# Carry's products on VectorE, a reordered third chunk, tiles of 112 slots, single-pass slot products and constant matmuls around the experts

## The chip, the core and the metric

The kernel runs on one core of a Trainium2 chip. Its time is device microseconds of one execution. TensorE (PE) multiplies matrices, VectorE (DVE), ScalarE (ACT) and GpSimd (POOL) work on vectors, and SyncE (SP) issues most of the transfers. TensorE's clock has two levels, 1.2 and 2.4 GHz; the profile gives the granted clock as a share of the higher one. The profile's PEld is TensorE's load of the stationary operand ("weights"), which overlaps the products.

## The reference

Three stages follow one another. The first is a linear recurrence with complex decays over 768 steps, for 4 x 8 heads of 48 dimensions:

```python
scale = np.minimum(mag, 0.999) / (mag + 1e-06)
a_re_n, a_im_n = (a_re * scale, a_im * scale)
for t in range(S):
    new_re = ar * S_re - ai * S_im
    new_im = ar * S_im + ai * S_re
    kv = np.einsum('bhd,bhe->bhde', k[:, :, t], v[:, :, t])
    S_re, S_im = (new_re + kv, new_im)
    y[:, :, t] = np.einsum('bhd,bhde->bhe', q[:, :, t], S_re)
```

The second takes its 3072 tokens of 384 numbers and sends those with x @ w_skip > 0 to one of eight experts, the one with the largest logit (1500 tokens with the inputs of seed 0, between 175 and 217 for an expert):

```python
h = np.maximum(xc[mask] @ w1[e], 0.0)
y[mask] = gate_w[mask, None] * (h @ w2[e])
out[do_compute] = xc + y
```

The third is a feed-forward layer, h = x @ w_in (2048 wide), g = h * tanh(softplus(h)), g @ w_out.

## The kernel before

**Attention (L45 to L850).** The sequence is cut into 24 chunks of 128 tokens (NT, six for each of four batch entries). Logarithms and angles of the decays are made for units of up to three chunks (`w`, nine units); `phase(n)` says where chunk n stands in its unit (k = 0, 1, 2) and which unit is being prepared. For each chunk TensorE's `step(n)` makes the scores (L753), turns back the last chunk's result (`back`, L737), adds up logarithms or angles for a later unit (`log_sums`, L691, `angle_sums`, L710 and L711), forms k-v products for the state (L776), transposes the next chunk's q and k (`turn`, L730), and multiplies att with v and q with the state (L800, L803). VectorE masks the scores (`mask`, L569), rounds the angles (`wrap`, L543 and L545, whose th_frac the next angle sum waits for), rotates q (`rotate_q`: L551, L560, L561), makes the logarithms (`log_mag`, `log_ratio`) and the state (`add_kv`, L583, `carry_on`, L594). GpSimd rotates k (L190, L191). ScalarE evacuates the transposes (`evacuate`, L373) and the result (`columns`, L381) and does all transcendental functions, with a table load where it changes between logarithms and sines.

From chunk to chunk the state is multiplied by a factor per head and dimension. `carry(w)` makes these factors for unit w on GpSimd: from rows that SyncE gathers (g_rows), three products of 2 or 3 partitions x 384 (L199, L203). TensorE transposes them (`carry_turn`, L717), ahead of the scores of the first chunk of a unit, and `carry_on` uses them. The order of work on each engine is written out by hand, chunk by chunk, with own branches for n = 0, 1, 2 and 3. Each engine works its list in order, so an instruction that waits holds all behind it.

**Check (L862 on).** A short block tests with two reductions on VectorE, one product on TensorE and a flag (bad_ok) whether the decays lie outside a range; all engines then branch on it. With the drawn inputs the slow path isn't taken.

**Routing (L1106 to L1377).** TensorE transposes all tokens (L1230), makes logits (L1244), transposes them back. VectorE then goes through a chain of small operations, each waiting for the one before (`link`): argmax, one-hot `hot`, counts per expert (two products on TensorE, L1263 and L1264), prefix sums, and for each token a slot inside a tile of 128 slots; a pair of tiles (PAIR = 256 slots) is what the experts work on at once, and every expert gets at least one pair. Two one-hot arrays, in_tile (times token number, and times gate weight, L1356) and in_slot (L1361), are multiplied by TensorE in plain fp32, 2 x 24 products (L1276), whose transpose (L1280) gives the lists tile_ids and tile_gates. GpSimd gathers the first pair's tokens (L1205). `keep_busy(times)` (L1236) issues constant products whose result nobody reads: 6 behind the counts, 6 when the tiles' starts are known (tiles_begun), 6 when slots are (placed). The next block starts when all engines have reached the end of this one.

**Experts (L1395 to L1602).** For each expert a loop over its pairs: TensorE makes the hidden layer (L1565 to L1567 with 256 columns, 8 x 3 x 3 = 72 products; a product of values split in a high and a low part of type float32r is three products), transposes the next pair's tokens (L1573), and makes the output (L1565 to L1567 with 384 columns, 48 products). ScalarE and VectorE evacuate and convert the next expert's weights (L1082, L1089); GpSimd gathers and scatters tokens (L1462, L1482).

**Feed-forward (L1605 on).** Eight groups of 384 tokens; TensorE transposes (L1784) and multiplies (L1774 to L1776, 384 columns).

## Time and profile before

| | us |
|---|---|
| median of 3 runs (912.07 to 913.77) | 912.6 |
| the profiled execution | 915.05 |
| its span | 913.3 |
| attention, until the last write of x_sb's rows | 278 |
| first transposes of the routing | 283.1 |
| first transposes of the experts | 330.7 |
| first transposes of the feed-forward | 486.1 |

| engine | busy us | share |
|---|---|---|
| PE | 843.6 | 92% |
| PEld | 785.2 | 86% |
| DVE | 583.3 | 64% |
| ACT | 528.1 | 58% |
| POOL | 154.9 | 17% |

Times in the rows are microseconds from the span's start, durations of single instructions in groups are ns. A plain fp32 product with 384 or 128 columns has two records in the trace, a float32r one has one. Products are pipelined, so the time from one start to the next, not the duration, is a product's price in a dense stretch.

### The profile page before, as it was taken

What the parts mean: (1) busy time and instruction counts of PE and PEld (TensorE: products, weight loads), DVE (VectorE), ACT (ScalarE), POOL (GpSimd) and SP (SyncE); (2) the same over time, 40 slices, a digit from 0 to 9 for tenths busy, and PEclk for the clock granted to TensorE, in tenths of its full rate; (3) what the DMA queues carried; (4) which work ended last, traced back from release to release, by engine and by line L of the source; (5) the groups of instructions that cost most, each with busy time, mean ns of one, the idle gap of its engine ahead of it and who ended that gap; (6) DMA issues with size and microseconds to landing.
All of it is one profiled execution on the core that took longest, in us unless ns stands there. A gap on an engine that the chain in (4) does not pass through costs nothing. (4 is left out here: it accounts for less than half of the span.)

```text
span 913.3 us, 15020 instructions
## 1 busy us (share of the span) xinstructions
PE 843.6 (92%) x5783; PEld 785.2 (86%) x5783; DVE 583.3 (64%) x833; ACT 528.1 (58%) x807; POOL 154.9 (17%) x165
## 2 busy tenths in 40 slices
PE   5779999999997659999996999999999999999998
PEld 4657778777885659999995989999999999999998
DVE  5685888889653766778852666556555555656453
ACT  7784878877543215555623556555555555555554
POOL 2542355334320022223230000000000000000000
PEclk8997999999998779999997999999999999999999
DMA  4331343412306045576622220000000000000000
GB/s 159 135 123 36 105 158 105 131 53 64 120 19 226 1 149 210 214 274 243 243 67 72 63 68 27 27 27 23 30 1 27 27 27 27 27 27 1 27 1 26
DMA packets 27237, 77.35 MB, mean 85 GB/s; under 512 B 3624, under 2 KB 16224, under 8 KB 25120
## 3 DMA queue, kind: packets, MB, share of 16 engines
q1 hardware_dynamic: 24864, 69.33, 22.4%
q0 software_dynamic: 2304, 7.08, 2.3%
q8 instruction: 46, 0.75, 0.3%
q14 instruction: 23, 0.19, 0.1%
HBM read 63.71 MB, written 12.59 MB: 84 GB/s over the span
## 5 line engine op out<-in xcount | busy, mean ns | idle before, releaser
L1746 DVE SCALAR_TENSOR_TENSOR tb<-tb,ps_ffn 128x384 f32<-128x384 f32 x128 | 65.2, 551 | 112.0 <-ACT tb L1695 112.0
L1774 PE MATMUL ps_ffn<-x_hi,w_ffn_hi 128*128 128x384 f32 x384 | 131.6, 343 | 4.5 <-DVE tb L1746 3.0
L1774 PE MATMUL ps_ffn<-w_ffn_hi,g_hi 128*128 128x384 f32 x384 | 132.0, 344 | 0.9 <-DVE g_lo L1754 0.9
L1776 PE MATMUL ps_ffn<-x_hi,w_ffn_lo 128*128 128x384 f32 x384 | 130.3, 339 | 0.0
L1775 PE MATMUL ps_ffn<-x_lo,w_ffn_hi 128*128 128x384 f32 x384 | 130.1, 339 | 0.0
L1776 PE MATMUL ps_ffn<-w_ffn_hi,g_lo 128*128 128x384 f32 x384 | 129.7, 338 | 0.0
L1775 PE MATMUL ps_ffn<-w_ffn_lo,g_hi 128*128 128x384 f32 x384 | 129.5, 337 | 0.0
L1691 ACT ACTIVATE tb<-tb 128x768 f32<-128x768 f32 x64 | 54.1, 846 | 90.9 <-DVE tb L1740 90.9
L1754 DVE TENSOR_TENSOR g_lo<-tb,g_hi 128x768 fp32r<-128x768 f32 x64 | 61.3, 958 | 58.4 <-ACT g_hi L1702 58.4
L1702 ACT ACTIVATE g_hi<-tb 128x768 fp32r<-128x768 f32 x64 | 54.2, 847 | 69.5 <-DVE tb L1746 69.5
L1774 PEld LDWEIGHTS ps_ffn<-x_hi,w_ffn_hi 128*128 128x128 f32 x384 | 72.6, 189 | 7.7 <-DVE tb L1746 5.4
L1774 PEld LDWEIGHTS ps_ffn<-w_ffn_hi,g_hi 128*128 128x128 f32 x384 | 72.1, 188 | 1.9 <-DVE g_lo L1754 1.2
L1089 DVE TENSOR_TENSOR w_lo<-w_raw,w_hi 128x768 fp32r<-128x768 f32 x64 | 57.0, 952 | 24.9 <-ACT w_hi L1082 24.9
L1775 PEld LDWEIGHTS ps_ffn<-x_lo,w_ffn_hi 128*128 128x128 f32 x384 | 72.7, 189 | 0.0
L1776 PEld LDWEIGHTS ps_ffn<-x_hi,w_ffn_lo 128*128 128x128 f32 x384 | 72.6, 189 | 0.0
L1775 PEld LDWEIGHTS ps_ffn<-w_ffn_lo,g_hi 128*128 128x128 f32 x384 | 72.2, 188 | 0.0
L1776 PEld LDWEIGHTS ps_ffn<-w_ffn_hi,g_lo 128*128 128x128 f32 x384 | 72.1, 188 | 0.0
L373 ACT ACTIVATE qkT<-ps_att 96x512 f32<-96x512 f32 x96 | 51.4, 590 | 34.1 <-PE ps_att L730 34.1
L1082 ACT ACTIVATE w_hi<-w_raw 128x768 fp32r<-128x768 f32 x64 | 48.6, 834 | 32.7 <-PE ps_moe L1567 32.7
L1687 ACT ACTIVATE tb<-ps_ffn 128x384 f32<-128x384 f32 x128 | 57.2, 480 | 9.7 <-PE ps_ffn L1776 9.7
L1740 DVE SCALAR_TENSOR_TENSOR tb<-tb 128x768 f32<-128x768 f32 x64 | 61.3, 959 | 2.2
L1565 PE MATMUL ps_moe<-xe_hi,w_hi 128*128 128x256 f32 x192 | 55.5, 289 | 2.0 <-DVE xe_lo L1518 2.0
(217 smaller groups left out, 1837.0 us busy)
## 6 DMA issues: line engine op xcount, KB each, us to landing
w_raw<-w_in SPq DMA_DIRECT2D x16, 1536.0 KB, 6.4
qk<-qk_in SPq DMA_DIRECT2D x24, 384.0 KB, 3.3
v<-v_in SPq DMA_DIRECT2D x24, 192.0 KB, 3.4
x_all<-x_sb SPq DMA_DIRECT2D x4, 1152.0 KB, 4.6
xg<-x_all SPq DMA_DIRECT2D x24, 192.0 KB, 2.8
out<-ob SPq DMA_DIRECT2D x24, 192.0 KB, 1.9
re<-a_re_in SPq DMA_DIRECT2D x7, 576.0 KB, 3.9
im<-a_im_in SPq DMA_DIRECT2D x7, 576.0 KB, 4.9
```

Source lines behind the costliest of these rows:

```text
L373: act.activation(qkT[n % 2][:, u % 2, 4 * (u // 2):4 * (u // 2) + 4, :], psT[(n * 4 + u) % 3][0:2 * D].rearrange("p (h t) -> p h t", h=4), ...
L1089: dve.tensor_tensor(quarter(lo, i), quarter(raw, i), quarter(hi, i).bitcast(F32), ALU.subtract).then_inc(done, 1)
L1565: pe.matmul(out_ap, l_hi, r_hi, start=start, stop=False)
L1687: act.activation(tb[j % TB][:, f], psH[j % 2][:, f], ACT.Exp).then_inc(e_ok, 1)
L1691: act.activation(tb[j % TB][:], tb[j % TB][:], ACT.Ln, bias=1.0, scale=0.5).then_inc(ln_ok, 1)
L1702: act.activation(g_hi[j % GB][:], tb[j % TB][:], ACT.Copy).then_inc(hi_ok, 1)
L1740: dve.scalar_tensor_tensor(t[:], t[:], 2.0, t[:], ALU.add, ALU.mult).then_inc(n_ok, 1)
L1746: dve.scalar_tensor_tensor(t[:, f], t[:, f], 1.0, psH[j % 2][:, f], ALU.subtract, ALU.mult)\
L1754: dve.tensor_tensor(g_lo[j % GB][:], tb[j % TB][:], g_hi[j % GB][:].bitcast(F32), ALU.subtract)\
L1774: pe.matmul(out_ap, l_hi, r_hi, start=start, stop=False)
L1775: pe.matmul(out_ap, l_hi, r_lo, start=False, stop=False)
L1776: return pe.matmul(out_ap, l_lo, r_hi, start=False, stop=stop)
```

## The change

- Attention: `carry` moves from GpSimd to VectorE, behind add_kv(0) for unit 1, behind rotate_q(4) in chunk 2 for unit 2, behind rotate_q(n + 2) in chunks with k = 2 for the others. In chunk 2, wrap(s) moves ahead of rotate_q(4) and ScalarE's evacuate_three(3) ahead of a table load and log_tan(3). In chunks with k = 0, carry_on moves behind rotate_q and wrap, and TensorE's carry_turn from ahead of the scores to behind the next chunk's first transposes, waiting for kv_read instead of state_ok. With k = 2, wrap moves ahead of lowest.
- Constant products: 5 at the attention's end, 4 and 6 in the check, 14 ahead of the counts, 11, 9 and 25 in place of 6, 6 and 6, 24 behind the lists' transpose, 28 at the experts' end.
- Tiles have 112 slots (TILE), a pair 224; MAX_TILES goes from 40 to 42.
- in_tile and in_slot become float32r arrays of their own; the gate weight is split into gw_hi and gw_lo, so that in_tile has three parts of 42 columns and each token tile needs one product (24 in all) instead of two.

Its core (the constants and the renamed widths in other lines are left out):

```diff
@@ gpsimd
-                if n == 0:
-                    carry(1)
-                if n != 1 and k == 2 and w < NU:
-                    carry(w)
                 if n + 2 < NT:
                     rotate_k(n + 2)
                 if n == 1:
                     square(3)
-                    carry(2)
@@ scalar, n == 2
                     angle(3)
+                    evacuate_three(3)
                     act.preload_act_table_set(LOG_EXP)
                     log_tan(3)
-                    evacuate_three(3)
@@ vector
+            def carry(w):
+                rows = LEN[w] - no_carry(w)
+                dve.wait_ge(ge_in, ge_count(w + 1))
+                if w > 1:
+                    dve.wait_ge(g_tr, w - 1)
+                dve.tensor_tensor(g_mid[0:rows], g_rows[0:rows, 0], g_rows[0:rows, 1], ALU.mult).then_inc(g_prod, 1)
+                dve.wait_ge(g_exp, w)
+                dve.wait_ge(g_prod, w)
+                for part in range(2):
+                    op = dve.tensor_tensor(g_both[0:rows, :, part], heads_of(g_mid[0:rows]), heads_of(g_rows[0:rows, 2]),
+                                           ALU.mult)
+                op.then_inc(g_pre, 1)
...
                     add_kv(0)
+                    carry(1)
                     rotate_q(2)
...
                     add_kv(2)
+                    wrap(s)
                     rotate_q(4)
+                    carry(2)
                     log_mag(3)
-                    wrap(s)
                     wrap(s + 1)
...
-                    advance(n)
+                    if n % NC < CK:
+                        add_kv(n)
                     rotate_q(n + 2)
                     if w < NU:
                         wrap(s + 2)
+                    if n % NC < CK:
+                        carry_on(n)
+                    if w < NU:
                         log_ratio(w)
...
                     rotate_q(n + 2)
+                    if w < NU:
+                        carry(w)
                     if w + 1 < NU:
+                        wrap(START[w + 1])
                         lowest(w + 1)
-                        wrap(START[w + 1])
@@ tensor, step(n)
-                if k == 0 and n > 2 and w - 1 < NU:
-                    pe.wait_ge(state_ok, kv_index(n))
-                    carry_turn(w - 1)
...
+                if k == 0 and n > 2 and w - 1 < NU:
+                    pe.wait_ge(kv_read, kv_index(n) + (c < CK))
+                    carry_turn(w - 1)
                 if c:
                     pe.wait_ge(state_ok, b * CK + c)
@@ routing, tensor
+            keep_busy(14)
             pe.wait_ge(strict_ok, 1)
...
-                for r in range(2):
-                    mm = pe.matmul(ps[r * P // 2:r * P // 2 + MAX_TILES, 7, 0:P], in_tile[:, j, r * MAX_TILES:(r + 1) * MAX_TILES],
-                                   in_slot[:, j], start=(j == 0), stop=(j == NT - 1))
+                mm = pe.matmul(ps[0:3 * MAX_TILES, 7, 0:TILE], in_tile[:, j], in_slot[:, j], start=(j == 0), stop=(j == NT - 1))
...
+            keep_busy(24)
@@ constants
-PAIR = 2 * P
-MAX_TILES = 2 * (NT // 2 + E_N)
+TILE = 112
+PAIR = 2 * TILE
+MAX_TILES = 2 * ((B * S + E_N * (PAIR - 1)) // PAIR)
```

## Rows read from the trace of the kernel before

**Rows 1.** The page's first line.

```profile
span 913.3 us, 15020 instructions
```

**Rows 2.** Windows: stretch, busy us of PE, PEld, DVE, ACT, POOL, clock, DMA share, GB/s.

```profile
100.00:150.00 50.00, 48.40 (x445) 39.32 (x444) 43.02 (x57) 40.61 (x62) 19.48 (x15) 1.00 0.35 109
```

**Rows 3.** Timeline, third chunk: start, us, engine, line, out<-in, count [idle before <-releaser].

```profile
60.61 3.11 DVE L560 TENSOR_TENSOR qrot<-qk,cos 128x384 f32<-128x384 f32 x1
...
66.18 0.55 DVE L543 TENSOR_SCALAR turns<-ps_att 128x384 f32<-128x384 f32 x1
...
67.47 1.62 PE L710 MATMUL ps_att<-frac,last_row 128*128 128x384 f32 x2 [3.27 <-DVE frac L545]
...
72.29 0.60 ACT L381 ACTIVATE yT<-ps_att 112x512 f32<-112x512 f32 x1 [3.16 <-PE ps_att L803]
...
72.00:76.00 4.00, 4.00 (x26) 3.81 (x23) 2.07 (x3) 2.81 (x3) 0.00 (x0) 0.50 0.21 54
...
79.81 1.52 PE L776 MATMUL ps_att<-v,krot 128*96 128x48 f32 x16
```

**Rows 4.** Timeline of TensorE, second chunk.

```profile
48.15 1.53 PE L776 MATMUL ps_att<-v,krot 128*96 128x48 f32 x16 [0.55 <-DVE state L594]
```

**Rows 5.** Timeline and a window, twentieth and twenty-first chunk.

```profile
243.54 0.60 ACT L381 ACTIVATE yT<-ps_att 112x512 f32<-112x512 f32 x1 [0.43 <-PE ps_att L803]
...
244.88 0.51 PE L717 MATMUL ps_att<-ident,g_both 3*96 3x3 f32 x8 [1.39 <-POOL g_both L203]
...
245.00:250.00 5.00, 5.00 (x41) 4.98 (x41) 1.38 (x2) 0.49 (x1) 1.64 (x2) 0.71 0.42 120
...
256.27 0.60 ACT L381 ACTIVATE yT<-ps_att 112x512 f32<-112x512 f32 x1 [0.43 <-PE ps_att L803]
...
263.88 0.60 ACT L381 ACTIVATE yT<-ps_att 112x512 f32<-112x512 f32 x1 [0.43 <-PE ps_att L803]
```

**Rows 6.** Waits (us, times, longest), L203's group (mean ns), line L560 (min/median/max ns).

```profile
PE ps_att L717 <- POOL g_both L203: 2.4, 3, 1.4
...
L203 POOL TENSOR_TENSOR g_both<-g_mid,g_rows 2x384 f32<-2x384 f32 x8 | 10.3, 1301 | 1.4 <-ACT g_rows L341 1.0
...
L560 DVE TENSOR_TENSOR qrot<-qk,cos x24: 557/559/3107, 25.1 to 262.0; 128x384 f32<-128x384 f32 x24
```

**Rows 7.** Timeline of VectorE, the routing's transposes.

```profile
287.20 0.56 DVE L1294 COPY xT_r<-ps_route 128x384 f32<-128x384 f32 x1 [0.72 <-PE ps_route L1230]
...
288.38 4.49 DVE L1294 COPY xT_r<-ps_route 128x384 f32<-128x384 f32 x7 [0.62 <-PE ps_route L1230]
```

**Rows 8.** Timeline, the routing's chain.

```profile
304.97 2.77 PE L1236 MATMUL ps_route<-ident 128*128 128x128 f32 x12
...
312.97 1.15 DVE L1356 TENSOR_TENSOR x_sb<-x_sb,gw 128x960 f32<-128x960 f32 x1
...
315.40 7.09 PE L1276 MATMUL ps_route<-x_sb 128*40 128x128 f32 x96 [2.31 <-DVE x_sb L1361]
```

**Rows 9.** Timeline of TensorE, the experts' last round.

```profile
460.04 0.28 PE L1565 MATMUL ps_moe<-xe_hi,w_hi 128*128 128x256 f32 x1
...
468.68 0.82 PE L1573 MATMUL ps_moe<-ident,xg 128*128 128x128 f32 x6
...
469.69 0.34 PE L1567 MATMUL ps_moe<-w_hi,hid_lo 128*128 128x384 f32 x1
...
470.21 0.34 PE L1567 MATMUL ps_moe<-w_hi,hid_lo 128*128 128x384 f32 x1
```

**Rows 10.** A window, timeline at the experts' start, the chain at the feed-forward's start.

```profile
325.00:326.00 1.00, 0.00 (x0) 0.00 (x0) 1.00 (x2) 0.00 (x0) 1.00 (x1) 0.82 0.00 0
...
326.67 1.19 POOL L1205 DMA_INDIRECT xg<-x_all,tile_ids  x1 [0.30 <-issue]
...
330.75 1.51 PE L1573 MATMUL ps_moe<-ident,xg 128*128 128x128 f32 x6 [7.23 <-PEq L1171]
...
491.70 0.32 PE ps_ffn L1774
```

More of the change, by code:

```diff
@@ L192, in rotate_k @@
                     .then_inc(k_rotated, 1)
-            def carry(w):
-                rows = LEN[w] - no_carry(w)
-                pool.wait_ge(ge_in, ge_count(w + 1))
-                if w > 1:
-                    pool.wait_ge(g_tr, w - 1)
-                pool.tensor_tensor(g_mid[0:rows], g_rows[0:rows, 0], g_rows[0:rows, 1], ALU.mult).then_inc(g_prod, 1)
-                pool.wait_ge(g_exp, w)
-                pool.wait_ge(g_prod, w)
-                for part in range(2):
-                    op = pool.tensor_tensor(g_both[0:rows, :, part], heads_of(g_mid[0:rows]), heads_of(g_rows[0:rows, 2]),
-                                            ALU.mult)
-                op.then_inc(g_pre, 1)
             square(2)
@@ L900, in _, with keep_busy @@
         def _(pe):
+            def keep_busy(times):
+                for _ in range(times):
+                    pe.matmul(ps[:, 5, 0:P], ones[:], ones[:], start=True, stop=True)
+            keep_busy(4)
             pe.wait_ge(viol, 1)
             pe.matmul(ps[:, 4, 0:2], ones[:], out_of[:], start=True, stop=True).then_inc(summed, 1)
+            keep_busy(6)
             pe.wait_ge(bad_ok, 1)
@@ L1150, in routing @@
     off = sb("off", [P, NE1, 1])
-    in_slot = x_sb[:, :, 0:P]
-    in_tile = x_sb[:, :, P:P + 2 * MAX_TILES]
+    in_slot = sb("in_slot", [P, NT, TILE], F32R)[:]
+    in_tile = sb("in_tile", [P, NT, 3 * MAX_TILES], F32R)[:]
     hot_tile = x_sb[:, :, 2 * P:2 * P + MAX_TILES]
@@ L1308, in _ @@
             dve.tensor_copy(number_f[:, :, 0], number[:])
-            dve.memset(off[:, E_N], float(2 * TL * P))
+            dve.memset(off[:, E_N], float(2 * TL * TILE))
             link(dve.tensor_copy(iota_ef[:], iota_e[:]))
@@ L1594, in _ @@
                     for h in range(2):
-                        half = slice(h * P, (h + 1) * P)
+                        half = slice(h * TILE, (h + 1) * TILE)
                         pe.wait_ge(y_ok, t * 2 + h + 1)
@@ L1602, in _ @@
                         mm.then_inc(y_sum, 1)
+            for _ in range(28):
+                pe.matmul(psH[0][:, 0, 0:P], ident[:], ident[:], start=True, stop=True)
 def feed_forward(nc, ctx, loads, x_all, out, ident):
```

83 lines of the change are left out of this document (44 added, 39 removed).

## The prediction, made before the changed kernel ran

> **What bounds the kernel now.** I read the page first, for the span [rows 1] and for TensorE's clock by slice, then a window of the steady part, then the timelines of the places where TensorE stands idle or its clock is at 0.5. TensorE is busy for 48.4 of 50 us in a steady stretch of the attention [rows 2], and without a gap in the experts' rounds [rows 9], so most of the time is its own work. It loses time at few places: the third chunk, the twentieth, the routing and the two block changes after it, each with a stretch at half clock. The feed-forward's products stay as they are, so what can be won lies ahead of 490 us.
>
> **Part 1: carry's products leave GpSimd.** Eight carries of three small products move to VectorE. A product of 384 elements in a row costs GpSimd about 1.3 us [rows 6], VectorE about 0.56 us (the nearest row is the median of its product of q and cos, with 128 partitions instead of 2 or 3 [rows 6]); so VectorE gets 8 x 3 x 0.56 = 13 us more work, one carry costing some 1.65 us (they overlap a little). In return a stall goes: in the third chunk VectorE's product of q and cos took 3.11 us [rows 3] where its median is 0.56 [rows 6]; it ran while GpSimd's carry did. Three instances of the 24 took 3.1 us and two 1.2, in sum 3 x 2.55 + 2 x 0.62 = 9 us. VectorE's own balance is so 13 - 9 = 4 us more, spread over eight units of which it sits idle some 4 us each; this I take as hidden, except at the start. In the first chunk VectorE has no gap and TensorE's products for the state already wait for it [rows 4]; there carry(1) now stands ahead of rotate_q(2), mask(1) and the state's update, so that everything behind comes 1.65 us later: a loss of 1.7 us.
>
> The Trainium skill (SBUF — State Buffer, section "SBUF: two separate sides") says that a VectorE operation with two SBUF inputs and a GpSimd operation that reads SBUF take a shared port pair in turns, the loser blocked for the whole instruction. The 3.11 us row agrees. By that rule carry's products can now be the ones that wait for GpSimd's products of k; rival 3 has what that would give.
>
> **Part 2: TensorE's wait for the carry.** It waited three times for GpSimd's last product, 2.4 us in all [rows 6]. Now carry_turn stands behind the scores, the state's products and three quarters of the next turns, some 6 us later, and waits for the state's read only. Two of the waits (1.0 us together) simply go. The third, 1.39 us at the twentieth chunk, costs more [rows 5]: the clock falls to 0.71 and 0.5 behind it, and this chunk takes 256.27 - 243.54 = 12.7 us where the next, of the same work without a unit, takes 263.88 - 256.27 = 7.6. I take 4.6 of these 5.1 us as won; bounds: 1.4 (the clock falls all the same) and 5.1. In the eighteenth chunk TensorE waited 0.8 and 0.7 us for VectorE behind one of the 3.1 us stalls; 1.5 us go with it.
>
> **Part 3: the third chunk.** TensorE waited 3.27 us for frac of wrap(6), which VectorE began only at 66.18, behind rotate_q(4) and log_mag(3) [rows 3]; after that the clock was 0.5 until about 80 us (the window from 72 to 76 [rows 3]). Now wrap(6) comes ahead of rotate_q(4); its sum ends at about 61.4 us, so it is done by 62.6 and the wait is gone. What is late next: VectorE has 1.9 us idle before wrap(6), then rotate_q(4) to 65.5, carry(2) to 67.3, log_mag(3) to 68.6; ScalarE stands at log_norm(3) until that and 2.3 us more, to 71.0, with evacuate_last(3) and columns(2) queued behind it. These were at 68.6 and 72.3 before. So the second half of the scores comes at about 71.6 instead of 74.5, the mask ends at 74.3 instead of 77.4, the state's products start at about 74.5 instead of 79.8. That is 5.3 us if TensorE has its full clock there; with half clock in the 2.8 us gap behind the first scores some 2 us less. I take 5.0; bounds 1 and 7. ScalarE's evacuations ahead of the table load only bring turn's last quarter forward, into time that is free.
>
> The attention gives -1.7 + 1.0 + 4.6 + 1.5 + 5.0 = 10.4; I take off 1.0 for waits on VectorE that the steady units gain: 9.4 us, range 2 to 15.
>
> **Part 4: constants ahead of the routing.** Before, TensorE had nothing between 280.4 and 283.1 us, and its first transposes ran at half clock: two tiles per 1.2 us (287.20 to 288.38 [rows 7]), later two per 4.49 / 7 = 0.64. Some eight tiles went slowly, 5.3 us instead of 2.7. With 15 constant matmuls spread over the change the gap is some 1.4 us, and the clock held longer than that after 323.5 us (it is at 0.82 only in 325 to 326 [rows 10]). Worth 2.6 us, less 0.6 for the branch behind six constants that end about 1 us after the flag: 2.0, range -1 to 2.6.
>
> **Part 5: the routing's own chain.** VectorE's chain sets it. A constant matmul is two records; 12 records took 2.77 us at half clock [rows 8], so one costs 0.23 us at full clock and 0.46 at half. The 14 ahead of the counts take 3.3 us, the slack is 3.7: covered at full clock, 2.8 us too many at half. At full clock the counts are 0.7 us sooner. One in_tile pass more costs 1.15 us [rows 8]. The slot products took 7.09 us in 96 records [rows 8] and now are 24, one record each, of which the last 8 follow VectorE's last part: VectorE is done at 318.7, TensorE at 319.6, the copy starts at 319.9 instead of 322.53; one copy instead of two gives 0.3. Sum for the first ids: 0.7 + 2.6 + 0.3 = 3.6 us. But behind them stand 24 constants, 5.8 us from 319.9 to 325.7, where GpSimd's last gather (ended at 327.86 [rows 10]) now ends at 324.3: if the block waits for TensorE, only 2.2 of the 3.6 us arrive. I take 2.2, and 0.8 for the six transposes at full clock (1.51 us before [rows 10]). The first products start some 6 us behind the constants and I count no full clock for them. Together 3.0 us, range -2 to 5.5.
>
> **Part 6: 112 slots in a tile.** There are 192 + 128 products with 256 and 384 columns per kind, so eight rounds of a pair, one for each expert. The drawn inputs give the experts between 175 and 217 tokens, which fit in 224, so it stays at eight rounds. Seventy-two products with 256 columns take 468.68 - 460.04 = 8.64 us [rows 9], 120 ns each; those with 384 columns (470.21 - 469.69) / 3 = 173 ns. The difference is 53 ns for 128 columns, so 224 columns take 120 - 13.3 = 106.5. Nothing is idle on TensorE in these rounds, so 72 x 13.3 ns x 8 = 7.7 us go. Bounds: zero, if the weights' load paces them already, and 8.5. Is anything late next? VectorE's first hid_lo of a round ended 8.17 us after the round's first product, TensorE would want it at 8.27. Just covered. Gathers and weights have some 6 us of slack.
>
> The Trainium skill (TensorE: Matmul & The Clock Gate, section "LDWEIGHTS (loading the stationary operand)") sets a load at its columns over 1.2, so 107 ns for 128. By that the saving would be 7.3 to 7.7 us, an estimate of the same size.
>
> **Part 7: constants ahead of the feed-forward.** 28 of them cover 477.8 to 484.5 us; the block changes at 486. The first products go at 0.32 us each [rows 10] for 3.5 us instead of 0.173: 1.5 us to win if the clock lasts to 489.4, five us behind the last constant with nine transposes between. I take half, 0.7.
>
> **Sum.** 9.4 + 2.0 + 3.0 + 7.7 + 0.7 = 22.8 us. The profiled execution of 915.05 us (span 913.3) [rows 1] becomes 892.3; the median of the runs lies 2.45 us lower, so 912.6 becomes about 890.
>
> **Rivals.**
> 1 (10 in 100): the products are paced by the load of 128 weights and don't shrink with the columns. A pace of 120 ns for 256 columns would fit that as well; against it, six transposes with such loads take 0.82 us in all [rows 9], the last one's way through the array among it. Then 7.7 us stay: 898.
> 2 (9 in 100), the slower side: products of this type in fewer than 256 columns run like the plain fp32 ones. No row shows the type below 256 columns. The fp32 constants cost 0.23 us for 128 columns at full clock, 1.8 ns a column, four times the 0.45 of the 384-column rows. At 1.8 x 224 = 403 ns the 576 products cost 576 x 283 = 163 us: 890 + 8 + 163 = 1061. It decides from 146 ns a product on, where the rest's 15 us are eaten up.
> 3 (14 in 100): VectorE becomes the attention's bound, since carry's products wait for GpSimd's as well (1.3 us each, once per carry), in a unit where it has 4 us of room. For it: it is busy in 43 of 50 us [rows 2]. Then the attention gains 1 us at most: 899.
> 4 (10 in 100): the constants keep the full clock everywhere, and the third chunk doesn't fall to half clock: 2.3 us in the first expert, 0.8 at the feed-forward and 3 in the attention more: 884.
> The forecast keeps 57 in 100.
>
> **Range and chances.** Two of the small cases together reach 904, the best ends 879; outside are rival 2 and a little on both sides. A measurement of this kernel tells about 0.2% from no change. Faster 0.88, within 0.2% 0.02, slower 0.10.
>
> **What would show it.** Third chunk: TensorE's wait at the sum of chunk 8 gone, columns(2) still at about 71 to 72 us. Twentieth chunk: about 7.6 us and clock 1.0. VectorE's q products all at 0.56 us; an L717 row without a wait. Routing: transposes at 0.64 us a pair from the start; slot products in 24 records of about 0.1 us. Experts: 0.106 us between starts, rounds of 16.6 us instead of 17.6. If these rows show 120 ns, rival 1 holds; if 400, rival 2. The prediction is wrong if the constants hold the block changes back, or if VectorE's carry stands in TensorE's way.

## The result and the profile after

| | before | after |
|---|---|---|
| median, us | 913.18 (4 runs, 912.07 to 916.06) | 902.65 (4 runs, 901.67 to 906.83) |
| profiled execution, us | 915.05 | 902.78 |
| its span, us | 913.3 | 900.8 |
| last evacuation of yT | 276.59 | 271.66 |
| first transposes of the routing | 283.1 | 278.3 |
| first transposes of the experts | 330.7 | 320.0 |
| first transposes of the feed-forward | 486.1 | 473.5 |

The ratio is 0.9892, with a 95% interval of 0.987 to 0.9914: 9.9 us faster (the medians of the table differ by 10.5), where 22.8 were forecast, so less than half of the gain came. The time lies inside the range of 879 to 904 and at its upper end.

The page's first line of the changed kernel, for [rows 1]:

```profile
span 900.8 us, 15312 instructions
```

Its windows, for [rows 2] and [rows 3] (stretch, busy us of PE, PEld, DVE, ACT, POOL, clock, DMA share, GB/s):

```profile
100.00:150.00 50.00, 48.16 (x452) 39.19 (x451) 43.12 (x57) 41.18 (x62) 17.14 (x12) 1.00 0.35 109
72.00:76.00 4.00, 3.47 (x14) 3.17 (x15) 3.78 (x5) 3.67 (x5) 0.00 (x0) 0.50 0.00 1
```

The third chunk is still at half clock. Its timeline (start, us, engine, line, out<-in, count [idle before <-releaser]), for [rows 3]:

```profile
62.01 0.56 DVE L525 TENSOR_SCALAR turns<-ps_att 128x384 f32<-128x384 f32 x1 [1.90 <-PE ps_att L714]
...
65.88 1.33 DVE L534 TENSOR_TENSOR g_mid<-g_rows 3x384 f32<-3x384 f32 x1
67.32 1.01 DVE L538 TENSOR_TENSOR g_both<-g_mid,g_rows 3x384 f32<-3x384 f32 x2
68.26 1.34 DVE L508 SCALAR_TENSOR_TENSOR wk<-vk,wk 128x1152 f32<-128x1152 f32 x1
...
68.48 0.77 PE L720 MATMUL ps_att<-ident,g_both 3*96 3x3 f32 x8 [2.60 <-DVE g_both L538]
...
72.53 2.08 PE L753 MATMUL ps_att<-qkT 96*128 96x128 f32 x8 [1.27 <-ACT qkT L355]
...
69.64 1.16 ACT L307 ACTIVATE vk<-wk 128x1152 f32<-128x1152 f32 x1 [4.70 <-DVE wk L508]
```

wrap's first operation (L525) moved from 66.18 to 62.01 and the 3.27 us wait is gone. What is late next here is carry(2): ScalarE stands 4.70 us until log_mag (L508) behind it, and TensorE 2.60 us for g_both. TensorE then waits 1.27 us more for ScalarE's qkT (L753); two experiments below show this second wait without the first.

Waits and lines of the attention, for [rows 6] (waits: us, times, longest; lines: min/median/max ns):

```profile
PE ps_att L713 <- DVE frac L527: 6.8, 6, 2.2
PE ps_att L720 <- DVE g_both L538: 2.6, 1, 2.6
...
L534 DVE TENSOR_TENSOR g_mid<-g_rows x8: 533/1348/1362, 39.8 to 242.8; 2x384 f32<-2x384 f32 x4, 3x384 f32<-3x384 f32 x4
...
L555 DVE TENSOR_TENSOR qrot<-qk,cos x24: 557/559/561, 25.1 to 257.1; 128x384 f32<-128x384 f32 x24
```

The q products no longer stall, but carry's first product does: 1.35 us in the median where 0.53 is its fastest. The twelfth chunk shows why, and what follows (timeline):

```profile
153.28 1.31 POOL L191 TENSOR_TENSOR krot<-qk,sin 128x384 f32<-128x384 f32 x1
153.66 1.34 DVE L534 TENSOR_TENSOR g_mid<-g_rows 2x384 f32<-2x384 f32 x1
...
155.11 1.02 DVE L538 TENSOR_TENSOR g_both<-g_mid,g_rows 2x384 f32<-2x384 f32 x2
...
162.11 0.88 PE L713 MATMUL ps_att<-frac,last_row 128*128 128x384 f32 x2 [1.46 <-DVE frac L527]
```

VectorE's product stands beside GpSimd's product of k. All VectorE does afterwards comes 2.4 us later, and TensorE waits 1.46 us for frac seven microseconds on.

The twentieth chunk (timeline), for [rows 5]:

```profile
243.26 0.60 ACT L363 ACTIVATE yT<-ps_att 112x512 f32<-112x512 f32 x1 [0.43 <-PE ps_att L806]
...
248.15 0.54 PE L720 MATMUL ps_att<-ident,g_both 3*96 3x3 f32 x8
...
251.34 0.60 ACT L363 ACTIVATE yT<-ps_att 112x512 f32<-112x512 f32 x1 [0.43 <-PE ps_att L806]
```

It takes 8.08 us instead of 12.73, and carry_turn (L720) has no wait.

The routing (timeline), for [rows 7] and [rows 8]:

```profile
280.98 5.14 DVE L1308 COPY xT_r<-ps_route 128x384 f32<-128x384 f32 x8 [0.62 <-PE ps_route L1244]
...
296.65 0.60 PE L1278 MATMUL ps_route<-hot,causal 128*128 128x216 f32 x2 [0.65 <-DVE hot L1334]
...
309.04 3.00 PE L1290 MATMUL ps_route<-in_slot,in_tile 128*126 128x112 f32 x24
```

The transposes run at 0.64 us a pair from the start, and the slot products take 3.00 us in 24 records.

The start of the experts (timeline), for [rows 10]:

```profile
320.04 1.15 PE L1589 MATMUL ps_moe<-ident,xg 112*128 112x112 f32 x6 [1.95 <-PEq L1185]
...
323.23 3.56 DVE L1101 TENSOR_TENSOR w_lo<-w_raw,w_hi 128x768 fp32r<-128x768 f32 x4
...
323.46 4.24 POOL L1474 COPY id_read<-tile_ids 112x2 int32<-112x2 int32 x1 [6.05 <-DVE xn L1538]
...
328.52 1.08 POOL L1478 DMA_INDIRECT xg<-x_all,id_read  x1 [0.82 <-POOL id_read L1474]
...
335.94 0.80 PE L1589 MATMUL ps_moe<-ident,xg 112*128 112x112 f32 x6 [2.72 <-DMA xg<-x_all,id_read]
```

and a window behind it:

```profile
338.00:340.00 2.00, 2.00 (x8) 1.90 (x7) 2.00 (x4) 2.00 (x4) 0.86 (x1) 0.50 0.00 0
```

Here is a new wait. GpSimd copies the second pair's numbers (id_read) in 4.24 us, ending behind VectorE's four subtractions and one more, so the gather is issued at 328.5, TensorE waits 2.72 us for it, and a stretch at half clock follows.

The last round and the change of block (timeline), for [rows 9] and [rows 10]:

```profile
448.50 0.27 PE L1581 MATMUL ps_moe<-xe_hi,w_hi 128*128 128x224 f32 x1
...
456.54 0.74 PE L1589 MATMUL ps_moe<-ident,xg 112*128 112x112 f32 x6
...
465.50 6.41 PE L1620 MATMUL ps_moe<-ident 128*128 128x128 f32 x56
...
473.49 1.17 PE L1802 MATMUL ps_ffn<-ident,xg 128*128 128x128 f32 x9 [1.58 <-PEq L1454]
...
477.57 0.52 PE L1792 MATMUL ps_ffn<-x_hi,w_ffn_hi 128*128 128x384 f32 x1
477.89 0.52 PE L1793 MATMUL ps_ffn<-x_lo,w_ffn_hi 128*128 128x384 f32 x1
```

(456.54 - 448.50) / 72 = 111.7 ns for a product with 224 columns, not 106.5. The feed-forward's first products are 0.32 us apart in spite of the 28 constants.

### The profile page after: what moved, and what is told of

The parts are those of the page before. It is cut to its first block and busy times, and to the rows that moved or that the text cites. A ratio compares the mean times of both kernels' runs of the same rounds, so it can differ in the third digit from the quotient of the medians.

```text
span 900.8 us, 15312 instructions
## 1 busy us (share of the span) xinstructions
PE 849.7 (94%) x5927; PEld 791.1 (88%) x5927; DVE 586.2 (65%) x860; ACT 524.8 (58%) x807; POOL 133.2 (15%) x141
## 5 line engine op out<-in xcount | busy, mean ns | idle before, releaser
L190 POOL TENSOR_TENSOR krot<-qk,cos 128x384 f32<-128x384 f32 x24 | 31.3, 1303 | 164.9 <-DVE qk L546 111.3
```

## The experiments

The ratios compare with runs of the kernel before on the same chip; the medians of those lay between 911.4 and 913.3 us. Distances to the changed kernel (902.65 us, ratio 0.9892) are differences of medians from different chips, so a small one has to show in the ratios as well.

**The attention's part alone.** The kernel before with the new attention code (the diff's hunks up to L850, without the last five constants).

> The kernel before with the attention's edits alone (carry on VectorE, the moved wraps, the moved carry_turn, the third chunk's order on ScalarE); routing, tiles and constants as before. Theory, from the two traces: the attention's last yT evacuation comes 4.9 us sooner (276.6 to 271.7) and nothing behind it changes, so 913.2 - 4.9 = 908.3. Rival: the routing eats part of it, since its first transposes are limited by something else; then 910 to 913. If the forecast's 9.4 us had been right and the other edits had masked it: 903.8.

910.51 us, ratio 0.9975 (0.996 to 0.9989): 2.3 us faster (1.5 by the two medians). Its last yT evacuation is at 272.00, 4.6 us ahead of the first trace of before, and the routing starts 6.35 us behind it, as in before (6.5), so it is not the routing that eats the difference: the rival's number holds and its reason doesn't. The 4.6 us of the trace are more than the medians hold; before_again (below) says why.

**Tiles of 128.**

```diff
-TILE = 112
+TILE = 128
```

> The changed kernel with tiles of 128 slots instead of 112, all else kept. Theory: a product of x with 256 columns costs 120 ns, one with 224 costs 111.7 (both from the traces), so 8 rounds x 72 x 8.3 ns = 4.8 us come back, and the slot products grow by 24 x 16 columns, below 0.3 us: 902.65 + 5 = 907.6. Rival A (the forecast's 106.5 ns was right and the rest is lost in the first round alone): 902.65 + 7.7 = 910.4. Rival B (small tiles themselves cause the first round's 2.7 us wait for the second gather, since its 72 products end 0.6 us sooner): the wait stays in about the same place and shrinks by the 0.6 us that the products take longer, so 906.9.

906.16 us, ratio 0.9946 (0.992 to 0.9971), so 3.5 us above the changed kernel by the medians and 4.9 by the ratios. The pace is 120.0 ns. From the first transposes of the experts to those of the feed-forward it takes 155.3 us, against 153.5 with 112. GpSimd's copy took 0.76 us here, and still the second transposes wait (timeline):

```profile
335.90 0.88 PE L1589 MATMUL ps_moe<-ident,xg 128*128 128x128 f32 x6 [1.60 <-DMA xg<-x_all,id_read]
```

That is 1.60 us instead of 2.72, and the clock behind it is 1.00 from 336 to 342, where it fell to 0.50 with 112. So the small tile won 4.8 us by pace and lost 3.0 of it: 1.1 by the longer wait, the rest, by difference, mostly by the clock behind it.

**The numbers' copy first.**

```diff
             keep(0)
+            dve.wait_ge(ids_ok, 1)
             low_part(dve, 0, loads.raw2, ...)
```

> The changed kernel with one wait more: VectorE starts the low part of the first expert's second weights only when GpSimd has copied the second tile's numbers (id_read). Theory: GpSimd's copy took 4.24 us because VectorE's four subtractions with two inputs in SBUF ran beside it (0.43 us in the kernel before, where it fell between two of them). Then the gather is issued 3.8 us sooner, TensorE's wait of 2.72 us at its second transposes goes, and the stretch at half clock behind it (337.3 to 341) goes too: copy 0.4 us, total gain 3.5 to 4.5, 898.6. Rival A: the copy is slow for another reason (it was waiting itself): it stays at 4 us, time 902.65. Rival B: the gather's own DMA is late whatever its issue, the wait stays at 2 us or more: 902 to 903.

898.73 us, ratio 0.9852 (0.9828 to 0.9877): 3.9 us below the changed kernel. Timeline:

```profile
323.21 0.18 POOL L1474 COPY id_read<-tile_ids 112x2 int32<-112x2 int32 x1 [6.13 <-DVE xn L1538]
...
323.43 3.56 DVE L1101 TENSOR_TENSOR w_lo<-w_raw,w_hi 128x768 fp32r<-128x768 f32 x4 [0.37 <-POOL id_read L1474]
...
332.77 0.74 PE L1590 MATMUL ps_moe<-ident,xg 112*128 112x112 f32 x6
```

The copy takes 0.18 us, the second transposes don't wait, and the clock from 338 to 340 is 1.00. The theory holds.

**No constants at the ends of the blocks.** The 24 and the 28 are taken out.

> The changed kernel without the 24 constant matmuls behind the routing's last transpose and the 28 behind the experts' last product. Theory, from the trace of the changed kernel: the experts' first products ran cold with them (0.21 us apart until 327) and the feed-forward's went cold after three, as before; they ended before GpSimd's last gather and held no block. They bring at most the 0.4 us of six transposes and nine others at full clock: 902.65 + 0.4 to 0.9 = 903.3. Rival (they hold the change of block): 901.0. Rival (they bring what the forecast said, 0.8 + 0.7): 904.2.

901.55 us, ratio 0.9883 (0.9856 to 0.9909): no difference from the changed kernel's 0.9892. The experts' first transposes stand 48.35 us behind the last yT evacuation, with the constants 48.38. They don't hold the block, and they bring no time that the medians show. But they do act. With them the clock was back at 1.00 in the window from 328 to 330, five us behind the experts' first product (322.99); without them it was 0.50 in that window, four us behind it (324.15), and 0.84 in the next. The second transposes then wait for the gather as late as before:

```profile
336.14 0.79 PE L1588 MATMUL ps_moe<-ident,xg 112*128 112x112 f32 x6 [0.61 <-DMA xg<-x_all,id_read]
```

They wait 0.61 us here and 2.72 with the constants, and no half clock follows here. From the first transposes of the experts to those of the feed-forward it takes 151.1 us without them and 153.5 with. What the 24 would bring when the gather comes early enough was not tried.

**Which part of the small tile makes GpSimd's copy slow.** First its own partitions:

```diff
-    id_read = sb("id_read", [TILE, 2], I32)
+    id_read = sb("id_read", [P, 2], I32)
-                pool.tensor_copy(id_read[:], tile_ids[0][0:TILE, bass.ds(t * 2, 2)])
+                pool.tensor_copy(id_read[:], tile_ids[0][:, bass.ds(t * 2, 2)])
```

> The changed kernel with GpSimd's copy of the tile's numbers (id_read) over 128 partitions instead of 112; nothing else, the gather still uses 112. With 128 slots that copy took 0.76 us beside the same four subtractions of VectorE, with 112 it took 4.24 us. Theory P (the number of partitions of GpSimd's copy decides whether it gets a turn between VectorE's operations): the copy takes 0.4 to 0.8 us in every round, the second tile's transposes don't wait, time as with the added wait: 898.7, plus or minus 0.8. Rival (the exact moment at which it starts beside VectorE's operations decides, or something else of the smaller tile): it stays at 3 to 4.3 us, 902.65.

902.67 us, ratio 0.9902 (0.9878 to 0.9925); the copy takes 4.23 us. The rival holds. Then VectorE's copy of the rows ahead of the subtractions:

```diff
-                dve.tensor_copy(xn[:], xg).then_inc(kept, 1)
+                dve.tensor_copy(xn[:], loads.xg[:]).then_inc(kept, 1)
```

> The changed kernel with VectorE's copy of the gathered rows (xn) over 128 partitions instead of 112 (the added rows are zeros); it stands just ahead of the four subtractions beside which GpSimd's copy of the numbers took 4.24 us with 112 slots and 0.76 with 128, while the number of partitions of GpSimd's own copy changed nothing. Theory (VectorE's copy with 112 partitions leaves the shared access in a state in which GpSimd gets no turn): the copy takes 0.76 us, the second transposes wait 0 to 1.6 us. Rival (it is something else of the smaller tile, the size of xe_lo or the moment): 4.2 us as before.

904.45 us in one run. The first copy still takes 4.24 us, the second one 0.65 us where the changed kernel shows 3.25. Half an answer from one trace: the copy's length can hang on the partitions of VectorE's operation before, but the first one, which costs the time, does not. Why GpSimd gets a turn behind the first of four subtractions with 128 slots, and behind none with 112, stays open.

**A later carry(2).** It goes behind log_mag(3), and carry_turn(2) behind the fourth chunk's scores.

```diff
                     rotate_q(4)
-                    carry(2)
                     log_mag(3)
+                    carry(2)
```

> The changed kernel with carry(2) behind log_mag(3) on VectorE instead of ahead of it, and TensorE's carry_turn(2) behind the fourth chunk's scores instead of ahead of them. Theory: the third chunk gave 2.5 us instead of 5.0 because carry(2) holds up log_mag(3) by 2 us and so ScalarE (4.7 us idle at log_norm(3), evacuate_last(3) and columns(2) behind it), and because TensorE stands at carry_turn(2) for 2.6 us. Then log_mag(3) comes at 66.2, columns(2) at about 70.3 instead of 72.4, the fourth chunk's state products at 75.5 instead of 77.7: 2.0 us sooner, 900.6. If TensorE's clock also stays up: 899. Rival: the half clock in this stretch has another cause and eats it, or carry_turn(2) now stands in the way of the state's products: gain below 0.5, 902.2 or more.

902.16 us, ratio 0.9894 (0.9867 to 0.992). TensorE's carry_turn is moved with it. The interval between the second and third evacuation of yT shrinks from 16.35 to 14.78 us, the next one grows from 14.27 to 15.27. The rival holds, in both of its halves (timeline):

```profile
71.22 2.08 PE L753 MATMUL ps_att<-qkT 96*128 96x128 f32 x8 [4.00 <-ACT qkT L355]
...
74.88 0.55 DVE L589 TENSOR_TENSOR state<-state,ps_att 96x384 f32<-96x384 f32 x1 [2.68 <-PE ps_att L720]
```

The state's update (L589) waits for carry_turn instead. And TensorE, no longer held by carry_turn, waits 4.00 us for ScalarE's qkT, with the clock at 0.50 from 72 to 76 as in the changed kernel.

**Bridges behind the transposes**, with the wait of ids_first:

```diff
             turn(0)
+            for _ in range(7):
+                pe.matmul(psH[0][:, 0, 0:P], ident[:], ident[:], start=True, stop=True)
```

and eight in the same way behind the feed-forward's first transposes.

> The changed kernel with VectorE's added wait for GpSimd's copy (898.7) and 7 constant matmuls behind the experts' first transposes and 8 behind the feed-forward's, in the 1.8 and 2.1 us in which TensorE waits there. Theory: the 24 and 28 constants ahead of the two changes of block bring nothing because the first products still come after 1.8 to 2.1 us without work (clock 0.50 from 320 to 326 and 0.57 from 477 to 481). With these bridges the first 19 products take 0.112 instead of 0.213 us (1.9 us) and the feed-forward's first 11 take 0.173 instead of 0.32 (1.5 us): 898.7 - 3.4 = 895.3. Rival A: the idle 1.6 to 2 us at the change of block itself let the clock fall, and the bridges run at half clock, end 1.5 us late and hold up the products: 900 or more. Rival B: in the experts the second gather now lands too late (wait 1 us or more): 896.5.

895.11 us, ratio 0.9814 (0.9791 to 0.9838), as the theory said. Windows over the first products of the experts and of the feed-forward:

```profile
325.00:327.00 2.00, 1.46 (x13) 1.28 (x13) 1.63 (x3) 0.13 (x1) 0.18 (x1) 1.00 0.99 418
473.00:475.00 2.00, 1.92 (x11) 1.92 (x12) 0.03 (x1) 0.03 (x1) 0.00 (x0) 1.00 0.49 153
```

The clock is 1.00 in both, and in the windows behind them; in the changed kernel it was 0.50 from 324 to 326 and 0.57 from 477 to 479.

**Carry back on GpSimd** in the changed kernel, all else kept.

> The changed kernel with carry's products back on GpSimd, where they stood in the kernel before; the moved carry_turn, wraps and ScalarE's order stay. Theory: moving them to VectorE brought little by itself. On VectorE a carry costs 2.4 us (its first product 1.35 us beside GpSimd's, two of 0.54), in sum 19 us, against 9 us of stalls on the q products that went. With the carry on GpSimd the last yT evacuation comes at 270.5 to 272.5 instead of 271.7, and the time is 901.5 to 903.5. Rival A (the move itself is the attention's gain): the stalls of 3.1 us are back and TensorE waits behind them in the third, eighteenth and twentieth chunk: 905.5 or more. Rival B (VectorE's extra work is what eats the gain): faster by 2 or more, 900.5 or less.

900.12 us, ratio 0.9873 (0.985 to 0.9896), and the last yT evacuation at 268.37 instead of 271.66. Below are the intervals between evacuations of yT (from the starts of the rows yT<-ps_att) that differ between kernels, in us. 2-3 and 3-4 are the prediction's third chunk, 20-21 its twentieth; 8-9, 11-12, 14-15 and 17-18 are the ninth, twelfth, fifteenth and eighteenth of the expectations.

| evacuations | before | before_again | after | carry_on_pool | turn_alone | order_alone | move_alone |
|---|---|---|---|---|---|---|---|
| 1-2 | 11.60 | 11.67 | 11.60 | 11.61 | 11.60 | 11.60 | 15.68 |
| 2-3 | 16.72 | 16.10 | 16.35 | 14.77 | 16.12 | 14.78 | 16.56 |
| 3-4 | 16.40 | 12.75 | 14.27 | 14.75 | 12.75 | 14.62 | 16.32 |
| 5-6 | 9.96 | 9.96 | 10.27 | 10.42 | 10.42 | 9.94 | 9.80 |
| 8-9 | 10.88 | 10.88 | 11.00 | 10.31 | 10.31 | 10.88 | 11.26 |
| 11-12 | 9.78 | 9.78 | 11.04 | 9.78 | 9.78 | 9.78 | 10.58 |
| 14-15 | 10.88 | 10.87 | 11.18 | 10.31 | 10.31 | 10.88 | 13.11 |
| 17-18 | 11.30 | 11.43 | 11.04 | 11.65 | 11.94 | 11.33 | 10.57 |
| 20-21 | 12.73 | 11.14 | 8.08 | 8.08 | 8.07 | 9.51 | 13.53 |
| first to last | 232.6 | 227.0 | 227.2 | 224.1 | 226.1 | 225.7 | 239.8 |

The move to VectorE (after against carry_on_pool) costs 1.6 us at 2-3 and 0.7, 1.3 and 0.9 in three later ones, and gives 0.5 at 3-4 and 0.6 at 17-18. Between the theory (901.5) and rival B (900.5 or less), rival B is nearer: the extra work on VectorE ate gains. The 2.5 us alone don't prove it, since the two intervals overlap, and this profiled execution (897.88) lies 2.2 us below its own median; move_alone (below) does.

The third chunk without carry on VectorE (timeline and window):

```profile
70.82 2.07 PE L754 MATMUL ps_att<-qkT 96*128 96x128 f32 x8 [3.52 <-ACT qkT L373]
...
72.00:76.00 4.00, 4.00 (x13) 2.75 (x12) 2.70 (x4) 1.96 (x3) 0.00 (x0) 0.50 0.00 1
```

TensorE waits 3.52 us for ScalarE's qkT between the two halves of the scores, and half clock follows. So carry(2) is not what keeps this chunk slow: the new order took the wait for frac away and put one for qkT in its place. order_alone shows the same (3.53 us, 0.50 from 72 to 76), and the best version below takes 14.74 us at 3-4 as well.

**The three parts alone, and before once more.** The row 3-4 of the table shows the trouble with the forecast's base.

> The kernel before once more, for a second profile. Its runs' spans reach from 907.4 to 913.9 us with a median of 909.7, and the profiled execution stood at 913.3. Theory: the third chunk's second half (16.40 us between the last two evacuations of yT that bound it, 12.75 in the kernel with carry_turn moved alone) or the twentieth chunk (12.73) is not as slow in every execution; one of them is 3 to 5 us shorter here and the span is about 910. Rival: both are as in the first profile and the difference is at the start (second chunk 11.6 or 15.5).

910.99 us, span 909.3. Windows of this execution over the same stretch as [rows 3]:

```profile
68.00:72.00 4.00, 3.09 (x10) 1.60 (x12) 1.28 (x3) 2.54 (x3) 0.00 (x0) 0.66 0.21 85
72.00:76.00 4.00, 4.00 (x43) 3.74 (x39) 3.42 (x6) 2.84 (x4) 0.00 (x0) 0.91 0.19 54
```

The same wait is there (3.24 us for frac), but the clock, 0.50 in both windows of the first trace, comes back at once, and the interval behind it takes 12.75 instead of 16.40 us; the twentieth chunk takes 11.14 instead of 12.73, with the same wait of 1.39 us in it. The theory holds. The 22 spans of before in this comparison reach from 907.0 to 915.3 with a median of 909.2. The first profile was a slow one, in just the places that the change touches.

carry_turn behind the scores, alone in the kernel before:

> The kernel before with one edit: TensorE's carry_turn stands behind the scores, the state's products and the next turns, and waits for the state's read only. Theory: it alone gives the twentieth chunk's 4.65 us (12.73 to 8.08), and 0.57 us each in the ninth and fifteenth chunk; sum 5.8, so 913.3 - 5.8 = 907.5 of span, 907 to 908 of time. Rival (carry has to leave GpSimd for it, since g_both comes too late): the wait moves to the new place and the twentieth chunk stays above 10 us: 911 or more.

911.32 us, ratio 0.9993 (0.9975 to 1.0011). The stall in the twentieth chunk goes in the trace (8.07), as the theory said, and yet the median does not move. Against before_again it wins 3.1 us there and 1.1 in two others; it loses 0.5 at 5-6 and at 17-18, and 1.2 each in the intervals 9-10 and 15-16 (10.79 and 10.78, where before has 9.56). From the first to the last evacuation that is 226.1 against 227.0 us, 0.8 us won, too little for the median to show. With the new order beside it (carry_on_pool) those two intervals are back at 9.57.

The order alone (wraps, carry_on, ScalarE's evacuations):

> The kernel before with the changed order alone (wrap of the unit's first sum ahead of rotate_q in the third chunk, carry_on behind the wraps, ScalarE's evacuations ahead of the table load); carry stays on GpSimd and carry_turn stays ahead of the scores. Theory: TensorE's 3.27 us wait in the third chunk goes and 3 to 4 us with it (second and third interval 16.72 + 16.40 against 14.77 + 14.75): ratio 0.996, 908 of time if before stands at 912. Rival (that chunk's slow half is chance of the clock and not every execution has it): 1 us or less.

909.72 us, ratio 0.9986 (0.9962 to 1.001). Against before_again it wins 1.3 us at 2-3 and loses 1.9 at 3-4, so nothing in the third chunk, and wins 1.6 in the twentieth. The rival was right on the third chunk: the clock's luck in the first trace, and the wait for qkT named above.

Carry on VectorE alone:

> The kernel before with carry's products on VectorE at the places of the changed kernel, and nothing else. Theory: the move costs 0.7 to 1.3 us in each of the ninth, twelfth and fifteenth chunk (as the traces with and without it show: 11.00, 11.04, 11.18 against 10.31, 9.78, 10.31) and 1.6 in the third, against 0.6 in the eighteenth: ratio to before 1.001 to 1.005, so slower by 1 to 4 us. Rival (the forecast: VectorE's balance is 4 us more work that hides, and the stalls' waits of 1.0 + 1.5 us go, the first chunk pays 1.7): 0 to 1 us faster. Rival B (the twentieth chunk's wait goes with it, since g_both comes from another engine): 4 us faster.

916.1 us, ratio 1.0062 (1.0027 to 1.0097): slower by 4.7 us in the medians, the only part that measurably moves the time the wrong way, and by more than the theory said. The ten executions fall apart: five lie between 911.4 and 914.5 us and five between 917.7 and 923.9. The profiled one took 922.09, so its trace shows the price at its highest. Its waits, a row and a window of its second chunk:

```profile
PE ps_att L716 <- DVE g_both L538: 5.4, 5, 2.2
...
49.05 2.73 PE L775 MATMUL ps_att<-v,krot 128*96 128x48 f32 x16 [0.84 <-DVE state L589]
...
52.00:56.00 4.00, 4.00 (x19) 2.83 (x19) 3.97 (x5) 2.02 (x4) 4.00 (x3) 0.51 0.02 6
```

Where carry_turn still stands ahead of the scores, TensorE waits five times for VectorE's product, 5.4 us, in place of three waits of 2.4 us in all for GpSimd's [rows 6].

The second chunk has a price of its own. TensorE waits 0.97 us for VectorE's re and 0.84 us for its state, half clock follows, and the interval 1-2 takes 15.68 us instead of 11.60. Of the 12 traces of kernels with carry on VectorE, five show 15.5 to 15.7 us there (move_alone, bridge, no_tail_constants, wide_rows, widths) and seven 11.6; the six with carry on GpSimd all show 11.6 to 11.7. Why only some executions fall into it is open.

**None of the added constants.**

> The changed kernel without any of the added constant matmuls (the attention's last five, the check's ten, 14 ahead of the counts, 5 + 3 + 19 more in the routing, 24 and 28 at the block ends). Theory: those ahead of and in the routing carry the 2.0 us of the transposes at half clock and up to 0.7 us of the counts, the ones at the block ends nothing (901.55 without them): 904.0. Rival (they carry the slot products too, which would run at half clock, and their clock): 905 to 906. Rival B (they carry nothing since the clock is up by itself): 901.5.

906.68 us, ratio 0.9937 (0.9913 to 0.9962), 4.0 us above the changed kernel. From the last yT evacuation to the first tile_ids it takes 46.19 us; with them 41.34, in the kernel with the attention's part alone 46.95. So of the 5.6 us that the routing's edits give up to there, the constants carry 4.9, and the first rival is right: the slow clock reached past the transposes (the slot products took 5.33 us here, 3.00 with the constants). One window of the routing without and one with them:

```profile
300.00:304.00 4.00, 3.24 (x16) 2.94 (x15) 3.58 (x16) 1.39 (x2) 0.00 (x0) 0.50 0.00 0
```

```profile
300.00:304.00 4.00, 3.07 (x26) 2.87 (x26) 3.61 (x14) 0.19 (x1) 0.00 (x0) 1.00 0.00 0
```

**What paces a product.** Every expert with other widths.

> The changed kernel whose products of x take, per expert, weights with m columns and c columns of x: (128, 224), (128, 192), (128, 160), (128, 128), (96, 224), (96, 192), (64, 224), (64, 160); the rest of these products is left out, so the output isn't the reference's, and the time is not the kernel's. The pace of 72 products in each expert's round is read. Theory A (the load of 128 columns of weights paces 224 columns at 111.7 ns): 192, 160 and 128 columns stay at 111 to 112, and (96, 224) falls to about 106. Theory B (columns of x set it with about 0.26 ns each over this range): 192 columns give 103, 160 give 95, and (96, 224) stays at 111.7. Theory C (0.416 ns a column and some 13 to 18 ns for each product): 192 gives 98, 160 gives 85.

First and last of 72 products (timeline) with 128 columns of weights and 192 of x, then with 96 columns of weights and 224 and 192 of x. With 128 columns of both they start at 383.00 and 390.88.

```profile
349.05 0.25 PE L1584 MATMUL ps_moe<-xe_hi,w_hi 128*128 128x192 f32 x1
...
356.96 0.27 PE L1586 MATMUL ps_moe<-xe_hi,w_lo 128*128 128x192 f32 x1
...
399.98 0.26 PE L1584 MATMUL ps_moe<-xe_hi,w_hi 128*96 128x224 f32 x1
...
407.36 0.27 PE L1586 MATMUL ps_moe<-xe_hi,w_lo 128*96 128x224 f32 x1
...
416.60 0.25 PE L1584 MATMUL ps_moe<-xe_hi,w_hi 128*96 128x192 f32 x1
...
422.97 0.25 PE L1586 MATMUL ps_moe<-xe_hi,w_lo 128*96 128x192 f32 x1
```

Divided by 71 the rows give 111.4, 103.9 and 89.7 ns, and the 128 columns of both 111.0. With 128 columns of weights 160 columns of x give 111.1 too; with 64 columns of weights 224 give 104.4 and 160 give 74.5. Theory A holds: 128 columns of weights set a floor of 111 ns, and below it a product with 224 columns would take 104.

**The best version**: carry on GpSimd, VectorE's wait for the copy, the two bridges.

> The changed kernel with three of its pieces mended: carry's products on GpSimd again (900.1 by itself), VectorE's wait for GpSimd's copy and the two bridges of constants (895.1 by themselves). Theory: the two touch different stretches, so 895.1 - 2.5 to 3.3 = 892.2. Rival: they overlap (the first round of experts waits for something else next): 894 or more.

891.77 us, ratio 0.979 (0.9765 to 0.9815). It is 10.9 us faster than the changed kernel, where the pieces by themselves gave 7.5 and 2.5: the gains add up.

## Why the prediction was wrong

The gain was less than half of the forecast, and two terms of the sum hold the shortfall: the attention's 9.4 us and the experts' 7.7. The balance from the spans, against before_again (909.3), which is near the median, sums to the 8.5 us between 909.3 and 900.8; against the first profile there are 12.5.

| stretch | forecast | against the first trace | against before_again |
|---|---|---|---|
| attention, to the last yT evacuation | 9.4 | 4.9 | 0.7 |
| from there to the experts' first transposes | 5.0 | 5.8 | 6.0 |
| from there to the feed-forward's first transposes | 7.7 | 1.9 | 1.4 |
| from there to the end | 0.7 | -0.1 | 0.4 |

**Part 1, the step that failed in mechanism.** "VectorE's own balance is so 13 - 9 = 4 us more ... this I take as hidden, except at the start" is wrong in both halves. A carry took 2.4 us, not 1.65, since its first product stands beside GpSimd's and takes 1.35 us, and the rest of VectorE's list is not idle where it falls: TensorE's waits for frac are 6.8 us, against 7.5 before, of which the third chunk's 3.3 are gone; with carry on GpSimd they are 5.1. The price is 3.3 us in the traces (271.66 - 268.37), 2.5 in the medians, and 4.7 where it stands alone. Rival 3 had the place and the mechanism: carry's first product waits for GpSimd's in seven of eight carries (1.33 to 1.36 us instead of 0.53), 0.8 us each and not 1.3. It limited the attention's gain to 1 us, and 0.7 is what came against a typical execution, all of it ahead of the first evacuation (44.43 against 45.36); from the first to the last there is none (227.2 and 227.0). The Trainium skill (SBUF — State Buffer, section "SBUF: two separate sides") names the shared port pair; by that rule the stall of the q products (3.11 us) could turn into one of carry's, and the 1.35 us rows agree. Rival 3's chance should have been above 14 in 100, since the forecast already leaned on the same rule for the gain. The loss of 1.7 us in the first chunk did not show in this execution: the first evacuations are 0.46 us later than in the first trace. Other executions of this attention code pay 3.9 to 4.1 us there, through the clock (bridge, no_tail_constants, wide_rows, widths; the rows stand at move_alone).

**Part 2.** Right in the place: the wait of 1.39 us is gone and the chunk takes 8.08 us, 4.65 less, where 4.6 were forecast. But the 12.73 us of the first trace were 11.14 in the second, and the moved carry_turn has its own small costs (0.5 and 1.2 us in four chunks). Alone it gives no measurable gain. The eighteenth chunk gave 0.3 to 0.4 us, not 1.5.

**Part 3.** wrap(6) and its wait behaved as worked out. The step that failed is "I take 5.0", out of 5.3 us "if TensorE has its full clock there": the half clock was to end with the wait. It stayed at 0.50 from 68 to 76. carry(2) put a wait of 2.60 us on TensorE and 4.70 on ScalarE, but it is not the cause of the half clock: with carry on GpSimd TensorE waits 3.52 us for ScalarE's qkT and the clock is 0.50 behind that. This is the gap behind the first scores, which the forecast saw, put at 2.8 us and priced at "some 2 us less", and then left out of the term. The new order moved the wait along the path over log_mag and ScalarE instead of removing it. The two intervals fell by 2.5 us from the slow instance and rose by 1.8 from the typical one.

**The base.** A profiled execution 2.45 us above the median was corrected by that number as a whole. Its excess was not spread out: it lay mostly in the third and twentieth chunk, 3.65 and 1.59 us (less 1.4 at the start), where the sum took its two largest terms of the attention.

**Parts 4 and 5.** Behind the 4.8 us by which the routing's first transposes came sooner, the counts won 2.0 us (forecast 2.0 + 0.7) and the way from there to the first ids 4.0 (forecast 2.9). The constants did not hold the block; they ended at 318.08, with the block open at about 320, so all of it arrived. The forecast had given the slot products 2.6 us and the constants the rest; no_constants turns that round, 4.9 for the constants and 0.8 for the remaining edits. That the sum of both parts (5.0 forecast, 5.8 to 6.0 measured) came out near is in part luck. The 24 at the end brought full clock sooner in the experts' first products, which the forecast did not count, and the late second gather took it back.

**Part 6, mis-sized.** A straight line through 256 and 384 columns gave 106.5 ns; measured were 111.7. Saved are 576 x 8.3 ns = 4.8 us, not 7.7. Rival 1 was right in kind, with a floor of 111 and not 120. The Trainium skill (TensorE: Matmul & The Clock Gate, section "LDWEIGHTS (loading the stationary operand)") puts a load of 128 columns at 107 ns; the floor in the rows lies 4 ns above that. A floor of 107 would have left the forecast's 106.5 almost as it was, so it gave no warning: the 5.2 ns between 106.5 and 111.7, times 576, are the 3.0 us missed. Part 6's second failed step is "Gathers and weights have some 6 us of slack": GpSimd's copy took 4.24 instead of 0.43 us, and with the 2.72 us wait and the half clock behind it that cost 3.9 us (ids_first). The gather was late even with a copy of 0.76 us (1.60 us in tile128), so part of the missing slack is the sooner start of the products and not the copy.

**Part 7.** 0.7 forecast, -0.1 or 0.4 measured; the constants had no part in it, since TensorE stood without work for 2.15 us between the transposes and the first product.

## What to carry to other kernels

Before costing a stall, read it in a second execution: where a clock falls behind a wait, the same wait cost 3.65 us more in one run than in another, and a term taken from a slow instance overstates the gain. Work moved off an engine to relieve a shared access takes the wait with it; ask beside what the moved operation will now run, and what stands behind it in its new list. A wait that an order takes away can come back on the next path: with frac early, TensorE waited 3.5 us for qkT, with the same half clock. A constant product helps where the gap behind it is short and where nothing else then holds what it speeds up: 52 of them ahead of two changes of block gave nothing in the medians, 15 behind the first transposes gave some 3.6 us.

## What the runs showed of the hardware

- A float32r product with 128 columns of weights takes 111 ns from start to start for 128, 160, 192 and 224 columns of x, 120 for 256; with 96 columns of weights 103.9 for 224 and 89.7 for 192.
- A GpSimd copy of 112 x 2 numbers took 0.18 us alone, 0.76 us beside four back-to-back VectorE subtractions in a kernel with 128 slots and 4.24 us beside the same four with 112. The cause is open.
- Executions of one program differ in where the clock comes back: 0.66, 0.91 and 1.00 in three windows of the third chunk in one execution of before, 0.50, 0.50 and 0.51 in the other.
- The same attention code takes 11.6 us in its second chunk in some executions and 15.5 to 15.7 in others, where the clock falls behind waits of 0.98 and 0.83 us; where it stays at 1.00 the one wait there is 0.35 us.
